# Attention and two expert layers: a second key buffer and a third value buffer for the first round of chunk steps, and the masking of the scores moved from VectorE to ScalarE and GpSimd

**Trace summary.** How to read it: one execution, slowest core, us unless ns; L and a number is a source line. 1 busy time by engine, 2 the same in 40 slices (tenths; PEclk the granted TensorE clock), 3 DMA queues, 4 the chain that set the end, 5 groups by cost and what they waited for, 6 DMA issues and landing times. The chain is left out here.

```text
span 1497.5 us, 26564 instructions
## 1 busy us (share of the span) xinstructions
PE 1186.0 (79%) x7793; PEld 1070.3 (71%) x7794; DVE 778.0 (52%) x1397; ACT 463.1 (31%) x867; POOL 463.2 (31%) x416
## 2 busy tenths in 40 slices
PE   0005877655887479999999945899999999999997
PEld 0004776644887358989999935798888989899996
DVE  7989699988333774422222259824253342522221
ACT  4107433147222412323232332222222222222221
POOL 2108423039010123332232200224243433433331
PEclk9999678778899579999999977899999999999998
DMA  9202573212676323111110033123414132211110
GB/s 290 52 0 92 164 247 75 71 60 87 180 198 174 127 95 117 32 37 36 37 37 22 9 131 130 43 70 124 146 63 138 57 132 91 99 61 59 54 37 1
DMA packets 106855, 137.56 MB, mean 92 GB/s; under 512 B 60678, under 2 KB 82909, under 8 KB 106288
## 3 DMA queue, kind: packets, MB, share of 16 engines
q1 hardware_dynamic: 86960, 89.54, 19.7%
q0 software_dynamic: 15520, 37.89, 7.8%
q10 hardware_dynamic: 4320, 9.44, 1.9%
HBM read 100.66 MB, written 35.78 MB: 91 GB/s over the span
## 5 line engine op out<-in xcount | busy, mean ns | idle before, releaser
L1158 PE MATMUL G<-WH,hH 128*128 x688 | 240.4, 349 | 9.9 <-DVE hL L1526 9.9
L1158 PE MATMUL G<-WLr,hH 128*128 x688 | 233.4, 339 | 0.0
L1158 PE MATMUL G<-WH,hL 128*128 x688 | 233.1, 339 | 0.0
L1142 PE MATMUL G<-WH,xH 128*128 x516 | 215.0, 417 | 16.7 <-DVE xL L1519 11.2
L1142 PE MATMUL G<-WLr,xH 128*128 x516 | 206.8, 401 | 0.0
L1142 PE MATMUL G<-WH,xL 128*128 x516 | 206.6, 400 | 0.0
L1247 ACT ACTIVATE hH<-TH 128x512 fp32r<-128x512 f32 x172 | 93.5, 596 | 354.9 <-PE TH L1167 354.9
L1252 ACT ACTIVATE room<-G 128x512 f32<-128x512 f32 x172 | 102.9, 598 | 279.5 <-PE G L1142 279.5
L1073 POOL DMA_INDIRECT xg<-x,idx x86 | 110.4, 1284 | 215.5 <-PE TX L1129 111.6
L1519 DVE TENSOR_TENSOR xL<-TX,xH 128x384 fp32r<-128x384 f32 x86 | 47.9, 556 | 245.5 <-ACT xH L1242 245.0
L1158 PEld LDWEIGHTS G<-WH,hH 128*128 128x128 f32 x688 | 129.9, 189 | 12.0 <-issue 12.0
(11 more groups left out here) (268 smaller groups left out, 2020.0 us busy)
## 6 DMA issues: line engine op xcount, KB each, us to landing
WL<-in_moe_w_dram SPq DMA_DIRECT2D x20, 1536.0 KB
k_scaled<-stage SPq DMA_DIRECT2D x32, 288.0 KB, 2.1
WL<-in_moe_w_dram ACTq DMA_DIRECT2D x6, 1536.0 KB
KN<-k_scaled SPq DMA_DIRECT2D x21, 288.0 KB, 3.8
WL<-in_a_re_dram SPq DMA_DIRECT2D x16, 288.0 KB, 4.8
WL<-in_a_im_dram SPq DMA_DIRECT2D x16, 288.0 KB, 5.7
WL<-in_q_dram SPq DMA_DIRECT2D x2, 2304.0 KB, 11.8
WL<-in_k_dram SPq DMA_DIRECT2D x2, 2304.0 KB, 14.2
```

Of the source, the lines that this page charges most:

```text
L1142: m = pe.matmul(G1[j][:], x[:, k * 128:(k + 1) * 128], w[:, bass.ds(slot, 1), at], start=(n == 0), stop=(n == 3 * KD - 1))
L1158: m = pe.matmul(G2[:, 0:DM], x[:, k * 128:(k + 1) * 128], w[:, bass.ds(slot, 1), at], start=(n == 0), stop=(n == 3 * KF - 1))
```

**Old kernel.**

- median of the runs: 1501.69 us
- the profiled execution's own time: 1499.21 us
- its span: 1497.5 us
- mean granted TensorE clock: 0.917
- TensorE (matmul) busy in the span: 1186.0 us, 79%
- VectorE busy: 778.0 us, 52%
- ScalarE, GpSimd busy: 463.1 and 463.2 us, 31% each
- a GpSimd select over 128x128 (L404), over 96x96 (L407) and over 96x1 (L410), from the timeline: 0.28, 0.26 and 0.17 us
- the scan multiply of L367 on VectorE at 213.68, 217.01 and 220.61 us, GpSimd idle: 0.34, 0.35 and 0.35 us
- the scan update of L370 at 217.94 us, GpSimd idle: 0.25 us
- the one at 220.99 us, with GpSimd tensor operations at 220.50 to 223.02 us: 2.15 us

**Reference program.**

```python
def _attn_ref(q, k, v, a_re, a_im):            # B, H, S, D = 4, 8, 768, 48
    mag = np.sqrt(a_re * a_re + a_im * a_im)
    scale = np.minimum(mag, 0.999) / (mag + 1e-06)
    a_re_n, a_im_n = (a_re * scale, a_im * scale)
    ...
    for t in range(S):
        ar, ai = (a_re_n[:, :, t, :, None], a_im_n[:, :, t, :, None])
        new_re = ar * S_re - ai * S_im
        new_im = ar * S_im + ai * S_re
        kv = np.einsum('bhd,bhe->bhde', k[:, :, t], v[:, :, t])
        S_re, S_im = (new_re + kv, new_im)
        y[:, :, t] = np.einsum('bhd,bhde->bhe', q[:, :, t], S_re)
    return y

def reference(**kwargs):
    ...
    x = attn_out.transpose(0, 2, 1, 3).reshape(B * S, H * D)      # 3072 x 384
    x = _moe_ref(x=x, **moe_kwargs)            # 8 experts of 384-1024-384, best one of 8
    return _moe2_ref(x=x, **moe2_kwargs)       # 8 experts of the same size, best two of 8
```

**Change tried.**

- In round 0 the last 24 of the 96 columns of K (CUT = 72) serve as a second buffer of key rows and a third buffer of values, once all slices have been staged and transposed. So both rounds have two buffers of key rows and three of values, and the loads of both are issued two steps ahead.
- The load of K is split: columns 0 to 71 as before, and the rest by a load of its own, which for round 1 is issued behind the last step of round 0. GpSimd waits for it before it scales or stages slices that reach past column 72.
- The scores are no longer multiplied by a mask on VectorE. ScalarE copies them from PSUM to P, 4 heads at a time, and GpSimd sets the masked part of P to zero in place with a select. TensorE writes new scores into a bank when the copy has been made, and makes the outputs when the select has been made. The mask tile is gone.

```diff
@@ -122,16 +121,20 @@
         biases, other = [flat[0:C, (2 + i * NE) * (N // C):(2 + i * NE + NE) * (N // C)].rearrange("p (c e) -> p c e", e=NE)
                          for i in range(2)]
 
-        late_k = flat[:, 2304 - H * W2:2304].rearrange("p (h x) -> p h x", x=W2)
-        late_v = flat[:, 2304 - H * W2 - DM:2304 - H * W2].rearrange("p (h d) -> p h d", d=D)
-        first_v = [V_all[:, i] for i in range(2)]
-        KN_of, V_of = [[KN_all], [KN_all, late_k]], [first_v, first_v + [late_v]]
+        LATE = H * W2 + DM
+        CUT = C - LATE // D
+        late = [K[:, CUT:, :].rearrange("p j d -> p (j d)"), flat[:, 2304 - LATE:2304]]
+        late_k = [r[:, DM:].rearrange("p (h x) -> p h x", x=W2) for r in late]
+        late_v = [r[:, 0:DM].rearrange("p (h d) -> p h d", d=D) for r in late]
+        KN_of = [[KN_all, late_k[u]] for u in range(NU)]
+        V_of = [[V_all[:, 0], V_all[:, 1], late_v[u]] for u in range(NU)]
         EXPERT_AT = (1, 6, 11)
 
         s_a = [sem(f"s_a{i}") for i in range(NSC)]
         s_qk = sem("s_qk")
         s_v = [sem(f"s_v{i}") for i in range(3)]
         s_late = sem("s_late")
+        s_k_rest = sem("s_k_rest")
         s_wg = sem("s_wg")
         s_const = sem("s_const")
         s_sq = sem("s_sq")
...
@@ -199,13 +203,12 @@
 
         def v_at(u, n):
 
-            slot = n % (2 + u)
-            return slot, n // (2 + u) + 1 + (STEPS // 2 if u and slot < 2 else 0)
+            g = u * STEPS + n
+            return g % 3, g // 3 + 1
 
         def k_at(u, n):
 
-            slot = n % (1 + u)
-            return slot, n // (1 + u) + 1 + (STATE_STEPS if u and slot == 0 else 0)
+            return n % 2, n // 2 + 1 + u * STATE_STEPS // 2
 
         FIRST_LINK = {n + 3: i for n, i in enumerate((1, 4, 7, 11, 14, 17, 20, 25, 28, 31, 36, 41, 46, MID + 1))}
         SQUARES = {0: 0, 1: 1, 2: 2, 3: 3, 5: 4, 6: 5, 8: 6, 9: 7}
...
@@ -262,16 +265,18 @@
                 if q_too:
                     sp.dma_start(Q.rearrange("p a b -> p (a b)"), q_v[u]).then_inc(s_qk, 16)
                 if k_too:
-                    sp.dma_start(K.rearrange("p a b -> p (a b)"), k_v[u]).then_inc(s_qk, 16)
+                    sp.dma_start(K[:, 0:CUT].rearrange("p a b -> p (a b)"), k_v[u, :, 0:CUT * D]).then_inc(s_qk, 16)
+
+            def load_rest_of_k(u):
+                if u:
+                    sp.wait_ge(s_y, u * STEPS - 1)
+                    sp.wait_ge(s_x, u * STEPS - 1)
+                sp.dma_start(K[:, CUT:].rearrange("p a b -> p (a b)"), k_v[u, :, CUT * D:]).then_inc(s_k_rest, 16)
 
             def load_v(u, n):
                 g, (c, bl) = u * STEPS + n, chunk_of(n)
                 slot = v_at(u, n)[0]
-                if g >= 2 and slot < 2:
-                    last = g - (2 if u == 0 or n < 3 else 3)
-                    sp.wait_ge(s_y, last + 1)
-                    sp.wait_ge(s_x, last + 1)
-                elif u and n >= 3:
+                if g >= 3:
                     sp.wait_ge(s_y, g - 2)
                     sp.wait_ge(s_x, g - 2)
                 sp.dma_start(V_of[u][slot][0:C], v_v[u * UB + bl, c]).then_inc(s_v[slot], 16)
...
@@ -288,14 +293,15 @@
 
                 c, bl = chunk_of(n)
                 slot = k_at(u, n)[0]
-                if u == 0 and n or u and n == 0:
-                    sp.wait_ge(s_x, u * STEPS + n)
-                elif u and n >= 2:
+                if n >= 2:
                     sp.wait_ge(s_x, u * STEPS + n - 1)
+                elif u and n == 0:
+                    sp.wait_ge(s_x, u * STEPS)
                 sp.dma_start(KN_of[u][slot][0:C], kd_in[u * UB + bl, c]).then_inc(s_kn[slot], 16)
 
             load_decays(0, SC_ORDER)
             load_qk(0, True, True)
+            load_rest_of_k(0)
             load_v(0, 0)
             load_gate()
             modality, bias, gates = router
...
@@ -317,14 +323,16 @@
                 for i in range(2):
                     sp.wait_ge(s_ks[i], 16 * (NST // 2) * (u + 1))
                 load_k(u, 0)
+                if u == 0:
+                    load_v(u, 1)
+                sp.wait_ge(s_t, staged((u + 1) * NST - 1))
                 if u:
                     load_v(u, 1)
-                    sp.wait_ge(s_t, staged(NU * NST - 1))
-                    load_k(u, 1)
+                load_k(u, 1)
                 for n in range(STEPS):
-                    if n + 1 + u < STEPS:
-                        load_v(u, n + 1 + u)
-                    elif u + 1 < NU:
+                    if n + 2 < STEPS:
+                        load_v(u, n + 2)
+                    elif n + 2 == STEPS and u + 1 < NU:
                         load_v(u + 1, 0)
                     if n >= 2:
                         store(u, n - 2)
...
@@ -334,11 +342,13 @@
                         load_decays(u + 1, SC_ORDER[0:2])
                     if n < STATE_STEPS:
                         swap_state(u, n)
-                    if n + 1 + u < STATE_STEPS:
-                        load_k(u, n + 1 + u)
+                    if n + 2 < STATE_STEPS:
+                        load_k(u, n + 2)
                     if u + 1 < NU:
                         load_decays(u + 1, SC_ORDER[2:4] if n == 0 else SC_ORDER[4:NSC] if n == 1 else ())
                         load_qk(u + 1, n == 2, n == 3)
+                if u + 1 < NU:
+                    load_rest_of_k(u + 1)
                 for n in range(STEPS - 2, STEPS):
                     store(u, n)
             sp.wait_ge(s_tf, NU * RING)
...
@@ -415,6 +421,13 @@
                 t1, t2 = nt[kk % 2]
                 g.wait_ge(s_sq, 2 * (kk + 1))
                 g.tensor_tensor(t1, t1, t2, ALU.add).then_inc(s_add, 1)
+
+            def masked_scores(u, n):
+                step = u * STEPS + n
+                for hf in range(2):
+                    g.wait_ge(s_pc, 2 * step + hf + 1)
+                    g.affine_select(out=P[:, hf], in_=P[:, hf], compare_op=ALU.is_ge, fill=0.0, base=0,
+                                    pattern=[[0, HG], [1, C]], channel_multiplier=-1).then_inc(s_p, 1)
 
             def diagonal(u, n):
 
...
@@ -449,8 +464,13 @@
                         g.wait_ge(s_t, staged(gm - 2))
                         g.wait_ge(s_ks[gm % 2], 16 * (gm // 2))
                     g.wait_ge(s_sc, gm + 1)
+                    if m * STJ + STJ > CUT:
+                        g.wait_ge(s_k_rest, 16 * (u + 1))
                     stage_slice(g, K, 1, gm, m, s_stk)
+                masked_scores(u, 0)
                 for n in range(STEPS):
+                    if n + 1 < STEPS:
+                        masked_scores(u, n + 1)
                     if n < STATE_STEPS:
                         diagonal(u, n)
                     if u + 1 < NU:
...
@@ -531,9 +551,21 @@
                     act.activation(L[:, (u * UB + bl) * NC + c, :], T[ring % BANKS][0:C, 0:NE], ACT.Copy).then_inc(s_tf, 1)
                     ring += 1
 
+                def scores_copied(n):
+                    g = u * STEPS + n
+                    for hf in range(2):
+                        act.wait_ge(s_s, 2 * g + hf + 1)
+                        if g:
+                            act.wait_ge(s_y, g)
+                        act.activation(P[:, hf], SC[hf][0:C, 0:HG * C].rearrange("p (h t) -> p h t", h=HG),
+                                       ACT.Copy).then_inc(s_pc, 1)
+
                 act.wait_ge(s_z0, u + 1)
+                scores_copied(0)
                 for n in range(STEPS):
                     g = u * STEPS + n
+                    if n + 1 < STEPS:
+                        scores_copied(n + 1)
                     act.wait_ge(s_y, g + 1)
                     for o in range(2):
                         at = slice(ODD * o, ODD * o + D)
...
@@ -656,20 +688,10 @@
                     dve.memset(buf, 0.0)
                 dve.memset(Z_all[:], 0.0).then_inc(s_z0, 1)
 
-                def masked_scores(n):
-                    g = u * STEPS + n
-                    for hf in range(2):
-                        dve.wait_ge(s_s, 2 * g + hf + 1)
-                        if g:
-                            dve.wait_ge(s_y, g)
-                        dve.tensor_tensor(P[:, hf], SC[hf][0:C, 0:HG * C].rearrange("p (h t) -> p h t", h=HG),
-                                          mask[:].unsqueeze(1).to_broadcast([C, HG, C]), ALU.mult).then_inc(s_p, 1)
-
-                if u:
-                    for i in range(2):
-                        dve.wait_ge(s_ks[i], 16 * (NST // 2) * NU)
-                    dve.wait_ge(s_t, staged(NU * NST - 1))
-                    dve.memset(flat[PAD, 2304 - H * W2 - DM:2304], 0.0).then_inc(s_late, 1)
+                for i in range(2):
+                    dve.wait_ge(s_ks[i], 16 * (NST // 2) * (u + 1))
+                dve.wait_ge(s_t, staged((u + 1) * NST - 1))
+                dve.memset(late[u][PAD], 0.0).then_inc(s_late, 1)
 
                 def sum_state(n):
 
...
@@ -717,12 +739,9 @@
                     link += 1
                     dve.wait_ge(s_dve, link)
 
```

(20 more changed lines are left out.)

**Forecast.** The prediction took VectorE to pace the first round and swap waits, with masks queued behind them on VectorE, to hold up the second. It summed 1501.7 - 9 - 9 = about 1483 us, range 1474 to 1493.

**Effect.** The edit hardly moved the run time (-0.34%).

With the change the kernel took 1496.6 us (median of 6 runs, 1493.05 to 1498.39) beside 1501.03 us before. The ratio is 0.9966 with a 95% interval of 0.9951 to 0.9981: faster, but by 4.4 us and not by the 18 to 19 us forecast.

A forecast was written before the change was run, and what follows sets the result against it.

The forecast's parts named there:

- the second term of its sum: Second round: masks leave VectorE's queue for idle ScalarE and GpSimd, gaining about 9 us of TensorE's 13.6 us wait for them.
- the microsecond a step: Second round: VectorE's queue then holds sum, swap wait and turn alone, about a microsecond less a step.
- the weight traffic: Second round: swaps that see denser weight traffic, with TensorE's 77.7 us, keep the gain to about 9 of 13.6 us.
- 15 us of masks: First round: 30 mask instructions of 541 ns, 15.1 us, leave VectorE, which sets the pace.
- GpSimd's disturbance: First round: GpSimd's selects slow the scan lines on VectorE, costing it 5 to 6 us.
- The selects: First round: two selects a step on GpSimd, estimated at 0.5 us for 384 columns, about 16 us over a round.
- TensorE's wait for key rows: First round: this wait, 16.9 us, goes too, since the key load starts a step ahead.
- The load of K's last quarter: Before the second round: the key room's rest lands before its last slices are staged, at no cost.

**Why the prediction was wrong.**

**The main cause.** The forecast gave each of the two rounds of chunk steps 9 us. The first round gave about that, 9.6 us in the profiled executions (148.1 to 138.5), 8.2 in the mean of all profiles with either first round. The second gave nothing and lost 4.4 us (103.85 to 108.21), because there the moved masks meet the loads of the expert weights. Three runs show that it is the masks. With only the masks moved the second round took 110.5 us; with only the buffers added it took 102.7 us. And with the whole change in the first round but the masks back on VectorE in the second, the rounds took 139.3 and 103.6 us and the kernel 1489.7 us, a ratio of 0.9928 to the kernel before, where the whole change had 0.9966. Two more, profiled once each, show that it is the weights: with their three loads put off until behind the round, it took 89.2 us with the masks on VectorE and 82.4 with the masks moved.

The step of the prediction that failed is the second term of its sum. It booked 9 of the 13.6 us that TensorE waits for masks in the second round as gained once the masks leave VectorE's queue. Those waits were for the greater part a wait for the swap, held up by the weights; with the masks gone TensorE waited 14.2 us for the turned state and for key rows instead, and the term measured 4.4 us more and not 9 less. (The swap is the exchange of the real and imaginary halves of the state by two DMAs, XS in the rows; the state is then turned by the decay of the chunk, Z.)

**Why the forecast for the second round looked sound.** It was read from two numbers of the whole stretch: VectorE waits 59.1 us for the swap of the state, and TensorE waits 13.6 us for masks that stand behind that wait in VectorE's queue. Both are sums over steps of two kinds. (The prediction set the 59.1 us beside a stretch of 90.4 us that begins at the third step; over all 16 steps VectorE was busy 37.9 of 103.9 us. Nothing in the sum hangs on it.) The longest waits before, on TensorE's timeline (start, length, operation, idle time ahead of it and its releaser):

```profile
400.72 1.60 PE L782 MATMUL S<-QT,KT 128*96 128x96 f32 x16 [2.32 <-DVE P L665]
...
433.58 2.88 PE L782 MATMUL S<-QT,KT 128*96 128x96 f32 x16 [3.74 <-DVE P L665]
...
470.18 2.88 PE L782 MATMUL S<-QT,KT 128*96 128x96 f32 x16 [6.19 <-DVE P L665]
```

12.3 of the 13.6 us stand in three places, each behind the issue of one expert's weights (3.1 MB, at 390.3, 424.1 and 458.2 us). VectorE's timeline of the kernel before at the second of them:

```profile
431.92 0.55 DVE L689 TENSOR_TENSOR sq<-XS,Gx 96x384 f32<-96x384 f32 x1 [6.77 <-DMA XS<-X]
...
432.98 1.01 DVE L665 TENSOR_TENSOR P<-S,mask 96x384 f32<-96x384 f32 x2
...
439.95 0.56 DVE L689 TENSOR_TENSOR sq<-XS,Gx 96x384 f32<-96x384 f32 x1 [5.49 <-DMA XS<-X]
```

VectorE waited 6.8 us for the swap, then it turned the state, and then came the masks. TensorE's wait was named after the masks and was made by the swap. (At the third place, behind a swap wait of 7.6 us, the bias of the tokens, work for the router behind the attention, took another 1.6 us of VectorE ahead of the masks.) With the three weight loads put off until behind the round it fell to 2.9 us, and the round to 89.2 us. The rest of the second round was not waiting for VectorE at all: between the pauses a step took 5.4 us before and after, which is TensorE's own work at full clock (from 408 to 429 us of the kernel before it was busy 20.8 of 21.0 us). So the microsecond a step that the prediction took off VectorE's queue had nothing to act on there.

**Why it became longer.** TensorE's timeline of the kernel with the change shows what came for the three waits (`stage` and KN are the two buffers of key rows):

```profile
391.55 0.38 PE L821 MATMUL Y<-P,V 128*48 128x96 f32 x4 [2.17 <-DVE Z L717]
...
396.10 1.56 PE L833 MATMUL W<-V,stage 128*96 128x48 f32 x16 [3.00 <-DMA stage<-k_scaled]
...
427.14 0.38 PE L821 MATMUL Y<-P,V 128*48 128x96 f32 x4 [2.25 <-DVE Z L717]
...
431.51 2.80 PE L833 MATMUL W<-V,KN 128*96 128x48 f32 x16 [2.58 <-DMA KN<-k_scaled]
...
463.29 0.38 PE L821 MATMUL Y<-P,stage 128*48 128x96 f32 x4 [1.34 <-DVE Z L717]
...
467.64 1.56 PE L833 MATMUL W<-stage 128*96 128x48 f32 x16 [2.81 <-DMA stage<-k_scaled]
```

At each weight load TensorE now pauses twice: 1.3 to 2.3 us for the turned state and 2.6 to 3.0 us for key rows. Since the copies of the scores no longer wait for the turned state, TensorE makes the next scores at once, and then waits for the state itself and for the key rows that are still behind the weights. The swap after the first one also comes sooner behind the weights: at the second load it was issued 9.3 us after them and not 10.4. At the second load, on VectorE's timeline:

```profile
425.74 0.56 DVE L711 TENSOR_TENSOR sq<-XS,Gx 96x384 f32<-96x384 f32 x1 [7.04 <-DMA XS<-X]
...
433.99 0.56 DVE L711 TENSOR_TENSOR sq<-XS,Gx 96x384 f32<-96x384 f32 x1 [6.64 <-DMA XS<-X]
```

Two swaps were waited for 7.0 and 6.6 us in a row, where it had been 6.8 and 5.5; at the first load the pair was 7.0 and 7.1, where it had been 6.9 and 4.4. In all VectorE waited 65.9 us for swaps instead of 59.1. The pauses also cost clock. The windows around the second load, before (the first two) and after (the last two); the granted clock stands behind the busy times:

```profile
408.00:429.00 21.00, 20.83 (x296) 19.84 (x295) 8.08 (x17) 5.88 (x15) 3.36 (x4) 1.00 0.58 162
429.00:440.00 11.00, 7.26 (x66) 6.75 (x65) 2.56 (x6) 1.39 (x4) 0.84 (x1) 0.69 1.12 314
...
406.00:423.00 17.00, 17.00 (x240) 16.32 (x239) 4.03 (x7) 7.82 (x21) 5.96 (x10) 1.00 0.58 157
423.00:443.00 20.00, 15.17 (x145) 14.29 (x144) 4.27 (x8) 4.16 (x12) 3.38 (x6) 0.66 0.76 211
```

By the lengths of the matmuls the half clock lasted from about 433.6 to 439.7 us before, and from 428.2 to 442 after, with a wait of 2.6 us in it. Of the three waits for key rows in the timeline above, the 16 state matmuls behind the second took 2.80 us; behind the first and the third they still took 1.56, as at full clock, and behind the first the half clock came a microsecond later (the next scores, at 399.36 us, took 2.85 us for 1.58). Over the round TensorE's idle time grew from 14.0 to 15.2 us and its busy time from 89.9 to 93.0 us: the clock makes more of the loss than the waits. The other kernels bear this out: with the masks on VectorE TensorE was idle for 14.0 to 14.9 us of the round and busy 87.8 to 89.9 us, with the masks moved idle for 15.2 and 15.3 and busy 93.0 and 95.2.

Holding back the copies of the scores until the state was turned, which is VectorE's old order without its work, took 2.7 of the 4.4 us of the round back: TensorE's busy time was 90.1 us again, its idle time 15.4. So the larger part, that of the clock, seems to come from TensorE running on and pausing twice; this rests on one profile, and profiles of one kind of second round differ by 1.2 us (masks on VectorE) to 2.2 us (masks moved). That the run's total, 1495.0 us with a ratio of 0.9941 to 0.9973, lies below that of the whole change is not shown. The rest, 1.6 us, stays open: the swaps were as slow in that run (66.7 us of waits), and why they meet more of the same traffic was not isolated. One candidate that was not tried by itself is that the scores need a copy and a select, 1.6 us from the start of the one to the end of the other (at 458.13 us of the kernel after), where the mask took 1.0.

The Trainium skill says, on the page "DMA: Bandwidth & Descriptors" under "Issuing engines are not separate DMA queues", that transfers issued by different engines run on the same 16 DMA engines and interleave. The trace agrees: the weights are issued by ScalarE and the swaps by SyncE, and in the second round of the kernel before the median time of a swap to its landing was 2.4 us with a longest of 7.0, and 2.2 with a longest of 3.7 when the weights were loaded behind the round.

**What would have been right.** To price the term as it is with the weights beside it, and to move the masks in the first round alone, which took the kernel to 1489.7 us. With the weights loaded behind the round, the moved masks shortened the second round by 6.8 us (89.2 to 82.4), three quarters of the 9 that were forecast, though in five waits for masks, two of them of 1.5 and 2.7 us, and not in every step. The prediction had named the weight traffic, and taken it as something that trims the gain and not as what sets the pauses.

**The first round: right in sum, and by other terms.** The forecast took 15 us of masks from VectorE and gave 5 to 6 back for GpSimd's disturbance. Measured: VectorE's busy time fell by 9.3 us and the stretch by 9.6 (8.0 to 9.7 and 6.9 to 9.6 over all profiles with these first rounds). So the size of the term was right. But the scan lines, on which the disturbance was to fall, grew only from 68.0 to 69.2 us, as the rows of the kernel after show (line, shapes, count, busy, mean ns):

```profile
L438 POOL TENSOR_TENSOR sq<-X,Gd 96x384 f32<-96x384 f32 x14 | 22.3, 1592 | 50.2 <-DVE X L703 50.2
L380 DVE TENSOR_TENSOR WL<-scan_t 128x96 f32<-128x96 f32 (+1 forms) x48 | 21.0, 437 | 1.0
L429 POOL TENSOR_SCALAR_AFFINE_SELECT P<-P 96x384 f32<-96x384 f32 x30 | 19.1, 658 | 19.7 <-ACT P L560 19.7
L377 DVE TENSOR_TENSOR scan_t<-WL 128x192 f32<-128x192 f32 (+1 forms) x48 | 18.7, 390 | 0.0
...
L376 DVE TENSOR_TENSOR scan_t<-WL 128x192 f32<-128x192 f32 (+1 forms) x48 | 16.7, 349 | 2.6 <-DVE WL L381 0.5
...
L381 DVE TENSOR_TENSOR WL<-scan_t 128x96 f32<-128x96 f32 (+1 forms) x48 | 12.8, 267 | 0.0
```

The selects took 658 ns on average and not 0.5 us. The rest of what was given back, about 4.5 us, is in the other work of VectorE: a multiply of the normalising averaged 697 ns for 530 before and two later instructions of it 683 for 583 and 527 for 446, 8 times each, and the last add of the state's turn 599 for 554, 14 times; the remainder was not followed up. And it took both halves of the change. The masks alone shortened the first round by 2.0 us, since TensorE then waited 25.5 us for key rows and VectorE 15.9 us for TensorE; the buffers alone by 4.1 us, since TensorE then waited 36.3 us for masks. The sum had counted VectorE's work alone; TensorE's wait for key rows was said to go, at no price.

**The load of K's last quarter** cost nothing: from the end of the scan to the first outputs of the second round 65.5 us passed before and 65.8 after.

**Behind the attention part** nothing was lost that the runs can show. The profiled execution after had a lead of 3.3 us at the bias add (the stretches give 4.9, its first outputs came 1.6 us later) and of 0.8 us at the end, but it was the slowest of its six runs, and the median moved by 4.4 us.

**What to carry to other kernels.**

A wait in a total is named after the last releaser. Before a wait is booked as a gain, look at when it happens: if it stands in a few places, ask what held up the releaser there, and whether the other steps would get faster at all. Work moved off an engine's queue also takes its order away, and that order may have been what kept the next transfers out of a burst. Where two waits take turns on one path (key rows and masks here), each alone may be worth little and both together their sum and more; and a change that helps one stage can be kept to that stage.

**What the runs showed of the hardware.**

GpSimd and VectorE slow each other in both directions, as far as the spans of GpSimd, which are rough in this profile, can tell, and it need not be VectorE that waits. On the timeline of the kernel after, GpSimd's multiply of 96x384 took 3.37 us, which took 0.84 at its shortest, while the scan multiplies beside it kept their 0.34 and 0.35 us:

```profile
244.39 0.34 DVE L376 TENSOR_TENSOR scan_t<-WL 128x192 f32<-128x192 f32 x1
...
244.56 3.37 POOL L438 TENSOR_TENSOR sq<-X,Gd 96x384 f32<-96x384 f32 x1 [4.03 <-DVE X L703]
...
244.66 0.35 DVE L377 TENSOR_TENSOR scan_t<-WL 128x192 f32<-128x192 f32 x1
...
247.25 2.13 DVE L380 TENSOR_TENSOR WL<-scan_t 128x96 f32<-128x96 f32 x1
```

In the last line it is a scan update that takes 2.13 us where undisturbed ones took 0.25. Both happen in the kernel before as well: its longest such multiply took 4.07 us, and a scan update 2.15. Two selects that take 1.0 us together took 1.70 at 221.45 us. The Trainium skill, page "SBUF — State Buffer", section "Who interferes with whom", has a VectorE instruction with two inputs in SBUF contend with a GpSimd instruction that reads SBUF, and says that the order of issue decides who blocks. The trace agrees that the two get in each other's way; it does not show the order of issue deciding, since GpSimd's multiply started 0.1 us ahead of the scan multiply of 244.66 us, which kept its time. That GpSimd can be the one that waits may be why 19.1 us of selects put only 1.2 us on the scan; no run isolates it.

The half clock about a short pause is the other: in the second round of the kernel before the windows with TensorE's waits of 3.7 and 6.2 us had 0.69 and 0.74 of full clock (429 to 440 and 463 to 476 us), and in the kernel after the one with two waits of 2.3 and 2.6 us had 0.66 (423 to 443 us); between them it was 1.00. A wait alone does not bring it at once: one of 2.2 us at 391.55 us stood in a window at 1.00 (377 to 395 us). With the masks moved this cost the round 3.1 us of busy time, for 1.2 us of idle time that the pauses added.
